# Moving the copy of the ninth transposed blocks from VectorE to ScalarE in a pooled-attention and feed-forward kernel

### What does this kernel compute?

```python
q_pool = q.reshape(B, H, S // 2, 2, D).mean(axis=3)     # B 4, H 8, S 1152, D 64
scores = scale * np.matmul(q_pool, k.transpose(0, 1, 3, 2))
scores = scores - np.max(scores, axis=-1, keepdims=True)
attn = np.exp(scores)
attn = attn / (np.sum(attn, axis=-1, keepdims=True) + 1e-09)
attn_out = np.matmul(attn, v)
x = attn_out.transpose(0, 2, 1, 3).reshape(B * S // 2, H * D)   # 2304 x 512
h = x @ w_in                                             # 512 x 2048
g = np.maximum(h, 0.0) + alpha * np.minimum(h, 0.0)
out = g @ w_out
```

### What does the change do?

The copy of the ninth blocks moves from VectorE's even step to the end of ScalarE's even step. ScalarE now waits for `bank2_ready`; when its copy is done it signals `ninth_copied`, and VectorE, which waits for that where its copy stood, passes `ninth_free` on to TensorE and takes the next maxima. In the program's start VectorE still waits for `bank2_ready` itself (L613).

```diff
--- before.py
+++ after.py
@@ -158,6 +158,7 @@
         tr_ready = [sem(f"tr{i}_ready") for i in range(2)]
         bank2_ready = sem("bank2_ready")
         ninth_free = sem("ninth_free")
+        ninth_copied = sem("ninth_copied")
         slot_free = [sem(f"slot{i}_free") for i in range(2)]
         inv_turned = sem("inv_turned")
         inv_stored = sem("inv_stored")
@@ -452,6 +453,11 @@
                 elif left == 0:
 
                     wi_high(0)
+                if s % 2 == 0:
+
+                    act.wait_ge(bank2_ready, 1).then_inc(bank2_ready, -1)
+                    nc.scalar.activation(ninth_columns(ninth_tiles(s)), ninth_blocks(ninth_tiles(s)),
+                                         ACT.Copy).then_inc(ninth_copied, 1)
                 if t == TILES - 2 and left > 0:
 
                     act.sem_inc(k_free[g], 1)
@@ -566,9 +572,8 @@
                     invert(INVERT[t])
                 if s % 2 == 0:
 
-                    dve.wait_ge(bank2_ready, 1).then_inc(bank2_ready, -1)
-                    nc.vector.tensor_copy(ninth_columns(ninth_tiles(s)),
-                                          ninth_blocks(ninth_tiles(s))).then_inc(ninth_free, 1)
+                    dve.wait_ge(ninth_copied, 1).then_inc(ninth_copied, -1)
+                    dve.sem_inc(ninth_free, 1)
                 if left > 1:
                     if s % 2 == 1:
```

### Where does the old version spend its time?

One profiled execution on the slowest core, in us unless ns is written; L12 is line 12 of the kernel. 1 busy time (PEld: TensorE's weight loads), 2 busy tenths in 40 slices (PEclk: granted clock), 3 DMA queues, 4 the chain that ended last, 5 costly groups with the idle time before them and its releaser, 6 DMA issues. The chain is left out here.

```text
span 891.2 us, 19945 instructions
## 1 busy us (share of the span) xinstructions
PE 859.3 (96%) x6577; PEld 613.0 (69%) x6577; DVE 514.0 (58%) x791; ACT 422.1 (47%) x936; POOL 205.2 (23%) x170
## 2 busy tenths in 40 slices
PE   6899999999999999999999999999999999999996
PEld 3455555555555555555557999998999998999985
DVE  4676777677777777767674344345444445344342
ACT  2666666666666666666663222224222224222222
POOL 3101010110101010110402322323233233322320
PEclk9999999999999999999999999999999999999999
DMA  8626543464435543464122122124222223322211
GB/s 194 147 65 153 130 115 96 114 152 98 124 97 137 134 110 100 111 152 109 51 85 70 59 60 70 60 61 128 64 67 59 62 68 100 90 60 70 59 35 71
DMA packets 42638, 84.37 MB, mean 95 GB/s; under 512 B 7536, under 2 KB 15728, under 8 KB 42608
## 3 DMA queue, kind: packets, MB, share of 16 engines
q1 hardware_dynamic: 40208, 79.28, 34.6%
q10 hardware_dynamic: 2400, 4.72, 1.6%
HBM read 79.18 MB, written 4.79 MB: 94 GB/s over the span
## 5 line engine op out<-in xcount | busy, mean ns | idle before, releaser
L743 PE MATMUL slot_ps<-ff 128*128 128x384 f32 x1152 | 218.0, 337 | 1.4 <-PEq L740 1.4
L743 PEld LDWEIGHTS slot_ps<-ff 128*128 128x128 f32 x1152 | 204.4, 188 | 11.1 <-issue 3.2
L529 DVE TENSOR_REDUCE neg_max<-s_ps 128x1 f32<-128x1152 f32 x144 | 194.7, 1352 | 19.9 <-DVEq L528 19.1
L759 PE MATMUL s_ps<-ff 128*128 128x512 f32 x720 | 182.4, 394 | 2.6 <-PEq L756 2.6
L657 PE MATMUL s_ps<-k_f,q_f 64*128 64x512 f32 (+1 forms) x640 | 164.3, 632 | 1.0 <-PEq L709 0.9
L435 ACT ACTIVATE e_sb<-s_ps,neg_max 128x1024 f32<-128x1024 f32 x144 | 159.8, 1110 | 0.0
L690 PE MATMUL pv_ps<-pt,v_f 128*64 128x256 f32 (+1 forms) x1152 | 155.1, 412 | 0.2 <-PEq L709 0.2
L759 PEld LDWEIGHTS s_ps<-ff 128*128 128x128 f32 x720 | 133.4, 188 | 27.1 <-issue 4.1
L690 PEld LDWEIGHTS pv_ps<-pt,v_f 128*64 128x64 f32 x1152 | 76.7, 136 | 95.8 <-issue 52.6
L581 DVE TENSOR_SCALAR e_sb<-slot_ps,alpha_sb 128x384 f32<-128x384 f32 x96 | 59.3, 617 | 115.1 <-DVEq L579 115.1
L353 POOL TENSOR_TENSOR q_raw<-q_raw 128x576 f32<-128x576 f32 x30 | 42.2, 1406 | 343.8 <-POOLq L352 343.8
(11 more groups left out here) (42 smaller groups left out, 511.5 us busy)
## 6 DMA issues: line engine op xcount, KB each, us to landing
k_f<-in_k SPq DMA_DIRECT2D x64, 288.0 KB, 4.3
q_raw<-in_q SPq DMA_DIRECT2D x62, 288.0 KB, 4.2
wi_raw<-in_w_in SPq DMA_DIRECT2D x48, 256.0 KB, 2.6
wo_raw<-in_w_out SPq DMA_DIRECT2D x48, 256.0 KB, 2.6
v_f<-in_v SPq DMA_DIRECT2D x32, 288.0 KB, 3.8
out<-pt ACTq DMA_DIRECT2D x6, 768.0 KB, 4.8
inv_bc<-sums SPq DMA_DIRECT2D x32, 80.0 KB, 3.7
k_end<-in_k SPq DMA_DIRECT2D x64, 32.0 KB, 3.9
```

Source lines behind the costliest of these rows:

```text
L529: nc.vector.tensor_reduce(out=neg_max[:, b:b + 1], in_=s_ps[:, S_AT[b]:S_AT[b] + NKEY], op=ALU.max, axis=AX_X, negate=True).then_inc(max_r ...
L743: ins = nc.tensor.matmul(slot_ps[h][:, 0:TOK], w[i][:, d * P:(d + 1) * P], x[h][:, d * TOK:(d + 1) * TOK], start=(d == 0 and w is wi_hi an ...
L759: ins = nc.tensor.matmul(y_ps[h][t], g[h][:, t * P:(t + 1) * P], w[i], start=(first == 0 and j == 0), stop=(last == 1 and j == 2))
```

### How fast was the old version?

| | |
|---|---|
| time, median of 3 (lowest to highest) | 893.23 us (893.14 to 893.24) |
| time of the profiled execution | 892.93 us |
| its span | 891.2 us |
| PE busy | 859.3 us (96%) |
| DVE busy | 514.0 us (58%) |
| ACT busy | 422.1 us (47%) |
| granted TensorE clock, mean | 0.999 |

### What was predicted before the run?

The prediction took a loop through bank 2, nearly as long as TensorE's work, as the bound: 5.9 us becomes 6.45, plus 0.1 for inversions, with collisions 6.6 to 6.65 a pair. Over 72 pairs, 893.2 + 20 = 913 us, range 902 to 923.

### Faster or slower?

Slower: a run takes 2.1% more time than it did.

The changed kernel takes 912.02 us (median of 4 runs, 911.55 to 912.51), against 893.18 us of the kernel before (893.14 to 893.24): a ratio of 1.0211, with a 95% interval of 1.0199 to 1.0224. The profiled execution took 911.55 us, with a span of 909.8 us.

The account below looks back on a forecast made before the run.

Parts of the forecast that it names:

- a second loop sets the pace beside TensorE: Attention stage: a loop through bank 2 is nearly as long as TensorE's own work, 6.2 us of a 6.34 us pair.
- VectorE's freed time buys nothing: Attention stage: taking the 0.42 us copy off VectorE gains nothing, since VectorE was waiting.
- The size: Whole kernel: 0.28 us more a pair over 72 pairs, 20 us in all, giving 913 us.
- a pair in which ScalarE's long exponential ends late: Even step: copy starts after the exponential, so the even maxima start near 318.0 instead of 317.44, 0.6 us later.
- the other pairs: Even step: the exponential ends about when bank 2 is ready, so only the handover, 0.3 us, is added.
- the loop without other hindrance: Bare loop through bank 2 in the attention stage: about 5.9 us before the change, 6.45 us after.
- the inversions: Inversions of the row sums on the loop: they delay the odd maxima in some pairs, adding 0.1 us on average.
- an allowance for collisions: Loop against TensorE's 6.2 us of work: with collisions, a pair takes 6.6 to 6.65 us.
- the worse place: End of ScalarE's even step: the copy stays inside the same loop but comes only after the long exponential.
- the handover to VectorE: Between the end of ScalarE's copy and the even maxima on VectorE: estimated at 0.2 us.
- Where TensorE waits: In front of the ninth transposes, L719: TensorE idles 5.4 us in 38 pairs for the odd tile's cut exponential.

### Why was the prediction right, and which step was off?

The main cause of the measured 18.8 us: the even tile's maxima start later after bank 2's scores are ready, 0.94 us instead of 0.53 us, because they now wait for the end of the copy of the ninth blocks by a semaphore instead of following it directly on VectorE. These maxima are part of a loop through bank 2 (transposes of the ninth blocks and bank-2 scores, copy, even maxima, even cut, odd maxima, odd cut, transposes again) that is nearly as long as TensorE's own work in a pair of steps. With ScalarE untouched and VectorE copying twice, so that the maxima started at 1.01 us, the kernel took 911.9 us, against 912.0 for the change. With the ScalarE work added but the maxima left alone it took 892.3 us, against 893.2 before.

**That a second loop sets the pace beside TensorE: right.** The prediction read it from TensorE's 5.4 us of waits for a cut exponential and from a pair in which each step of the loop followed the last. The runs showed it from outside: any delay in this one place, by a second copy on VectorE (911.9 us), by a signal from ScalarE that VectorE had to await before copying (903.8 us), or by a wait alone (907.8 us), slowed the kernel, while work beside the loop did not (892.3 us). Some 0.6 of the 0.41 us arrived in the pair (0.254 us). The rest presumably fell into pairs in which TensorE's own work set the pace, which no run shows apart. Of the 0.254 us, about 0.18 us was lost in waits of TensorE. The other 0.07 us stands in the profile as TensorE busy for longer (229.50 / 235 of 6.331 us is 6.18 us a pair, 223.16 / 235 of 6.585 us is 6.25); the ends of matmuls are modelled there, and what these 0.07 us are stays open.

**That VectorE's freed time buys nothing: right.** VectorE lost 24 us of work and the kernel got slower; the maxima waited up to 2.3 us with VectorE idle.

**The size: right in the sum, 913 against 912.0 us, but partly by luck, as errors in its terms cancelled.** In a pair in which ScalarE's long exponential ends late, the prediction let the copy begin at the exponential's end, take 0.4 us, and be followed 0.2 us later by the maxima, which then start about 0.6 us later than before. In the 19 of 61 pairs of this kind the copy began 0.12 us before that end, took 0.39 us, and the maxima followed 0.35 us after it: in sum 1.05 us after bank 2 was ready instead of 0.49 us, 0.56 us later. In the other pairs the prediction added 0.3 us; there the delay is 0.89 us, against 0.49 us in the pairs before in which VectorE was on time, so 0.4 us more. The shortest time from one even maxima to the next, the loop without other hindrance, was put at 5.9 us before and 6.45 us after, and was 5.88 and 6.33 us. The prediction's 6.6 to 6.65 us a pair then rests on 0.1 us for the inversions and an allowance for collisions, and no run shows these terms apart; the pair took 6.585 us.

On average the worse place is worth only 0.02 us: what the late exponential costs in 19 pairs is nearly made up, because the copy is no longer held up in the pairs in which VectorE was late. The step from the copy to the maxima went from -0.08 to 0.35 us, a swing of 0.43 us. The 0.35 us is what the prediction called the handover to VectorE and put at 0.2 us. Of the swing, 0.34 us is the wait for the copy's end: put in alone between VectorE's own copy and its maxima, with no work moved, it took the kernel from 892.9 to 907.8 us. The other 0.09 us is the instruction that relays the signal `ninth_free` to TensorE in front of the maxima; moving it behind them brought the changed kernel from 912.0 to 907.1 us. ScalarE's copy is 0.03 us shorter than VectorE's. Together: 0.02 + 0.43 - 0.03 = 0.41 us, to rounding.

**Where TensorE waits: only partly foreseen.** The prediction had it wait longer at the odd tile's cut exponential. In 235 us these waits grew from 4.7 to 6.4 us, and a new one of 4.3 us appeared for the even tile's long exponential, which hangs on the same late maxima.

The maxima can't simply be taken out from behind ScalarE's copy, as both read bank 2. The Trainium skill, PSUM — Partial Sum Buffer, section "PSUM bank collisions raise a hardware error", says that ScalarE and VectorE reading one bank in the same partitions at once is an error, at other columns too. No run here shows this; a kernel in which both read bank 2 together wasn't tried.

### What carries over to other kernels?

Before moving a step to a less busy engine, ask what follows it at once on the engine that it leaves: here two instructions in a row on VectorE overlapped by 0.08 us, and a semaphore between them cost in every round, 0.34 us for the wait and 0.09 us for one relayed signal. Such time was free beside the loop that sets the pace and was paid in it; that the engines are half idle says nothing, since the loop is made of their latencies. If the move must be made, let nothing stand in the queue between the wait and the step that the loop needs: signals for others go behind it. A second wait there, for something long done, cost 0.11 us as well; putting it in front of the wait that ends last might save that, but wasn't tried.

### What did the runs show of the hardware?

A wait of VectorE on its own last instruction cost here as much as one on another engine. The maxima followed VectorE's own copy by 0.26 us and ScalarE's by 0.26 us, each with that wait and one for the scores in between; without the wait on the copy they began 0.08 us before its end. A wait that was long satisfied cost too, when it stood behind the one that decides: with it VectorE's first copy started 0.26 us after bank 2 was ready, without it 0.15 us. The Trainium skill, VectorE: DVE Perf Modes, section "The DRAIN you can't avoid", says of a chain of copies that a semaphore after each costs nothing extra. It doesn't say whether its copies also waited for that semaphore. For a wait between the two instructions this case measures a cost, 14.8 us over the kernel, and there the measurement decides.
